# A kernel of attention and two dense layers: loads of the second phase reordered, one GpSimd wait moved, softmax sums placed after the split of g

## The edit

Four edits. In phase two, SyncE issues the resident weights of quad 7, the next tile's y and the first weights of the last layer after the slot's first refill (quad 4) in place of before it. GpSimd waits ahead of weight block 4 for the first split of g (g_split) in place of an intermediate of g (rest_done). After turn 2 of tile 0, TensorE leaves out four idle transposes (`keep_busy`). In tile 0, `normalise` (the softmax sums, reciprocals and products) of three of the bursts goes from directly behind g of block f to behind the split of g of block f, at the head of block f + 1; the last burst, and the one behind block 0, stay.

```diff
@@ SyncE
-            load_resident(7)
             store_y(NT - 1, range(KT - 1))
-            for i in range(N1, N1 + RAW):
-                load_weights(i)
             for t in range(NT):
-                if t < NT - 1:
+                if 0 < t < NT - 1:
                     sp.wait_ge(t_split, 7 * (t + 1))
                     load_y(t + 1)
                 for c, q_ in enumerate(STREAMED):
...
                             load_slot(i, STREAMED[(c + 1) % len(STREAMED)])
+                    if t == 0 and c == 0:
+                        load_resident(7)
+                        sp.wait_ge(t_split, 7)
+                        load_y(1)
+                        for i in range(N1, N1 + RAW):
+                            load_weights(i)
@@ GpSimd
                 if i == 4:
 
-                    pool.wait_ge(rest_done, 1)
+                    pool.wait_ge(g_split, 1)
@@ TensorE
-                if kt < KT - 1:
+                if kt < 2:
                     keep_busy(att_ps0[kt], 4)
@@ VectorE
                     if f >= 1:
                         split_g(t, f - 1)
+                    if first and f - 1 in bursts:
+                        normalise(t + 1, bursts[f - 1] + 1, probs[:])
...
-                    if scored_next:
+                    if scored_next and (not first or f == FB - 1):
                         normalise(*scored_next, probs[:])
```

## The program it belongs to

```python
# q, k, v: (8, 8, 576, 64); chunks of 64 tokens
scores = q_c @ k_c.T / sqrt(64)
attn = softmax(scores)
x = reshape(attn @ v_c)                          # 4608 x 512
h = x @ w_in                                     # 512 -> 2048
g = np.maximum(h, 0) + np.log1p(np.exp(-np.abs(h)))
y = g @ w_out                                    # 2048 -> 512
m = np.maximum(np.maximum(y @ w1, y @ w2), y @ w3)   # 512 -> 768
out = m @ w_out2                                 # 768 -> 512
```

## Baseline

| What | us |
| --- | --- |
| Median of three runs | 1394.59 (1394.17 to 1394.64) |
| The profiled execution's own time | 1394.33 |
| Its span | 1392.5 |
| TensorE busy, whole span | 1380.7 (99%) |
| VectorE busy | 956.4 (69%) |
| ScalarE busy | 734.8 (53%) |
| GpSimd busy | 91.4 (7%) |
| TensorE busy in 20 to 30 us | 8.80 of 10 |
| TensorE busy in 40 to 50 us | 8.90 of 10 |
| TensorE busy in 70 to 80 us | 9.13 of 10 |
| TensorE busy in 90 to 110 us | 20.00 of 20 |
| TensorE busy in 870 to 875 us | 4.24 of 5 |

### Profiler output for the unedited kernel

How to read it: one execution, slowest core, us unless ns; L and a number is a source line. 1 busy time by engine, 2 the same in 40 slices (tenths; PEclk the granted TensorE clock), 3 DMA queues, 4 the chain that set the end, 5 groups by cost and what they waited for, 6 DMA issues and landing times.

```text
span 1392.5 us, 25702 instructions
## 1 busy us (share of the span) xinstructions
PE 1380.7 (99%) x9896; PEld 1202.5 (86%) x9896; DVE 956.4 (69%) x1719; ACT 734.8 (53%) x1411; POOL 91.4 (7%) x86
## 2 busy tenths in 40 slices
PE   8999999999999999999999999999999999999999
PEld 6778888888888888888888889999999999999998
DVE  7877888878888878788886666735545464554633
ACT  5557566666666566566665765434334343334432
POOL 6960000000000000000000000200000000000000
PEclk9999999999999999999999999999999999999999
DMA  6522112121222121212110438644636355454532
GB/s 219 161 83 84 66 65 90 48 88 64 78 75 69 62 91 46 102 51 87 66 54 31 151 117 317 233 157 132 196 125 204 128 167 166 152 181 138 167 129 91
DMA packets 89834, 164.74 MB, mean 118 GB/s; under 512 B 9968, under 2 KB 10224, under 8 KB 89712
## 3 DMA queue, kind: packets, MB, share of 16 engines
q1 hardware_dynamic: 89424, 162.57, 35.0%
q10 hardware_dynamic: 288, 0.52, 0.1%
HBM read 127.66 MB, written 35.39 MB: 117 GB/s over the span
## 4 chain that ended last, share of the span: by engine, by line
PE 94%; DVE 3%; ACT 1%; DMA 1%; issue 0%; POOL 0%; POOLq 0%; DVEq 0%; ACTq 0%
PE pair L483 22%; PE pair L484 21%; PE pair L485 21%; PE pair L594 9%; PE pair L597 9%; PE pair L596 9%; PE pair L539 1%; PE pair L501 1%; DVE gsum L1117 1%; DMA res_win<-w_scratch 1%; DVE expo L1112 1%; DVE gsum L1120 0%; DVE row_max L962 0%; DVE row_sum L975 0%; PE pair L637 0%
## 5 line engine op out<-in xcount | busy, mean ns | idle before, releaser
L594 PE MATMUL pair<-t_hi,res_win 128*128 128x256 f32 x882 | 244.0, 277 | 0.8 <-DMA res_win<-w_scratch 0.8
L597 PE MATMUL pair<-t_lo,res_win 128*128 128x256 f32 x882 | 243.8, 276 | 0.0
L596 PE MATMUL pair<-t_hi,res_win 128*128 128x256 f32 x882 | 243.8, 276 | 0.0
L483 PE MATMUL pair<-x_hi,win_hi 128*128 128x512 f32 x576 | 228.8, 397 | 1.1 <-DVE gsum L1120 1.0
L483 PE MATMUL pair<-g_hi,wout_hi 128*128 128x512 f32 x576 | 224.4, 390 | 2.4 <-DVE g_lo L1016 2.4
L485 PE MATMUL pair<-x_lo,win_hi 128*128 128x512 f32 x576 | 224.6, 390 | 0.0
L484 PE MATMUL pair<-x_hi,win_lo 128*128 128x512 f32 x576 | 224.5, 390 | 0.0
L485 PE MATMUL pair<-g_lo,wout_hi 128*128 128x512 f32 x576 | 224.1, 389 | 0.0
L484 PE MATMUL pair<-g_hi,wout_lo 128*128 128x512 f32 x576 | 224.1, 389 | 0.0
L773 ACT CAST g_hi<-gsum 128x512 fp32r<-128x512 f32 x144 | 89.5, 621 | 234.3 <-DVE gsum L1120 229.7
L594 PEld LDWEIGHTS pair<-t_hi,res_win 128*128 128x128 f32 x882 | 165.6, 188 | 1.4 <-issue 0.9
(11 more groups left out here) (122 smaller groups left out, 2308.0 us busy)
## 6 DMA issues: line engine op xcount, KB each, us to landing
res_win<-w_scratch SPq DMA_DIRECT2D x273, 256.0 KB, 3.4
w_scratch<-combo SPq DMA_DIRECT2D x63, 256.0 KB, 2.0
y_scratch<-stage SPq DMA_DIRECT2D x36, 256.0 KB, 2.4
y_raw<-y_scratch SPq DMA_DIRECT2D x36, 256.0 KB, 4.2
out_dram<-stage SPq DMA_DIRECT2D x35, 256.0 KB, 2.0
q_sb<-q_dram SPq DMA_DIRECT2D x34, 256.0 KB, 3.2
v_sb<-v_dram SPq DMA_DIRECT2D x34, 256.0 KB, 3.2
k_sb<-k_dram SPq DMA_DIRECT2D x32, 256.0 KB, 3.8
```

What stands on the lines that cost most here:

```text
L483: pe.matmul(ps, w_hi, x_hi_, start=start, stop=False)
L594: pe.matmul(ps, hi, t_hi[:, i, kt], start=opens and kt == 0, stop=False, skip_group_check=True)
L596: pe.matmul(ps, lo, t_hi[:, i, kt], start=False, stop=False, skip_group_check=True)
L597: mm = pe.matmul(ps, hi, t_lo[:, i, kt], start=False, stop=kt == 1, skip_group_check=True)
```

## Expected

TensorE is busy 99% of the span, so only its idle time can be won: 0.5 + 0.8 + 0.6 = 1.9 us off 1394.59 gives 1392.7 us, 8 in 10 between 1390.4 and 1394.5.

## Measured

About level: a run takes 0.21% more time than it did.

The changed kernel takes 1397.28 us (median of 17 runs, 1396.40 to 1399.46) against 1394.64 us (17 runs, 1393.17 to 1395.46): 1.0021 times as long, 95% interval 1.0014 to 1.0027. The profiled execution spans 1395.2 us, where that of before spanned 1392.5 us.

What follows compares the result with a forecast made beforehand.

Steps and rivals of the forecast that it cites:

- the 0.8 us wait: Head of phase two: TensorE's one wait for streamed weights, removed by issuing later-needed loads behind the refill; 0.8 us won.
- The way to slower that the prediction named: Two g-bound bursts cost 0.62 us each, late weights 2 us, against 1.3 us won: 1396.5 us; slower: 0.04.
- 0.6 us for tile 0: Tile 0: gain counted from splitting g before the softmax sums, out of waits of 2.4 us and 1.0 us.
- 0.5 us for the four transposes at the start: Start: four idle transposes of 0.59 us left out, the turn behind them starts earlier; 0.5 us counted.
- GpSimd's pause: Tile 0: the longer pause leaves VectorE undisturbed a little longer and delays weight splits; no separate size given.
- The 0.62 us in which VectorE idles until g is rounded: Tile 0, each burst: VectorE idles 0.62 us until the rounding is done, which the sums used to cover.
- TensorE meeting g instead of the split: Tile 0: TensorE comes earlier to the next `hidden`, which began at 78.23, and waits there for g; no separate size.
- not to count the whole: Tile 0: only 0.6 us of 3.4 us counted, as each g follows the one before through ScalarE and VectorE.
- the weights that GpSimd splits later: GpSimd's longer pause pushes the weight splits back, without TensorE having waited for them; no cost counted.

## Afterwards

### Why the prediction was wrong

**The main cause.** The prediction was 1392.7 us, with a range of 1390.4 to 1394.5 us; 1397.28 us was measured, against 1394.64 us before. The kernel became slower because of the new place of the loads at the head of phase two: the 14 loads of quad 7, of y and of the last layer's weights (14 x 256 KB, 3.7 MB) now stand between two refills of the streamed slot. TensorE waited 4.0 us for the weights of quad 6, where before there was one wait of 0.8 us, for quad 4. With the new order as the only edit the kernel took 1399.31 us against 1394.41 us (ratio 1.0034, 1.0021 to 1.0046); with all edits but this one it took 1393.02 us. Putting only the seven loads of quad 7 back in front took the whole wait away: 1392.27 us, 0.9986 of the time before (0.9977 to 0.9995).

**The step that failed.** The prediction said that these loads are not needed until later, so that behind the refill for quad 4 they would remove the 0.8 us wait, and counted 0.8 us won. They did remove that wait, but the new order by itself lost 4.9 us. What was not asked is what they meet in their new place. SyncE issues in order, and it can send the refill of quad 4 only product by product as quad 2 uses up the slot: that took it from 861.09 to 868.9 us, with the transfers at 163 and 172 GB/s where they had run at 394 and 403. The old place used that free capacity. The new one sends 3.7 MB right after it, ahead of the refill for quad 6. In this stretch the loads landed in the order of their issue, with the transfers at 392 to 401 GB/s from 875 us on: the last of the 14 at 882.65 us and the first of quad 6 behind it at 883.32 us, when TensorE had been ready since 879.4 us.

The 0.8 us was there to be won: with quad 7's loads in front and only y and the weights behind the refill no wait was left, and the kernel took 1392.27 us, 0.75 us less than with the whole old order (1393.02 us; the intervals overlap). The way to slower that the prediction named, VectorE idle until g is rounded and weights split too late, at 1396.5 us, is not what happened, and that its number lies near the measured one is chance: with the tile-0 edits and the old order of loads the kernel took 1393.02 us, no slower than before.

**Bytes or issues.** Taking away only the bytes of quad 7's loads, or only their issues, left a wait. With the bytes cut to an eighth the refill was still issued at 875.70 us, and 2.8 us of wait remained (1395.99 us). With the seven loads made one transfer the refill was issued at 872.82 us, but took 9.85 us to land, and the wait was 4.0 us (1397.57 us). In the first of these y and the weights still stood in front too, so the late issue was not measured all by itself; nor was a kernel run with quad 7's loads behind and y and the weights in front. The Trainium skill ("DMA: Bandwidth & Descriptors", Issuing engines are not separate DMA queues) says that initiating transfers on several engines at once saves only the time that it takes to initiate them, as all transfers run on the same 16 DMA engines. No run here issues on a second engine; the run with one transfer shows the like on one, 2.9 us less issuing and a landing 0.65 us earlier.

**The clock, which was in no term.** After 4.04 us without a matmul the granted clock was 0.80 and 0.86 in the next two stretches of 5 us, and 13 matmuls started 0.22 us apart in place of 0.113 us: the 1.2 GHz level in place of 2.4, 1.45 us more. After the 0.76 us wait of before it did not fall. So 4.0 us of wait cost 5.5 us in this execution. The price varies: with quad 7's loads made one transfer the wait was 4.0 us too, and 26 matmuls ran at the lower level, 2.75 us more. The Trainium skill ("TensorE: Matmul & The Clock Gate", Part 1) gives N / 1.2 GHz from start to start at the lower level, by which 256 columns come to an estimated 0.213 us. The starts in the trace agree: 0.21 to 0.22 us.

**The start and tile 0: near in sum, wrong in parts.** The prediction counted 0.6 us for tile 0, and 0.5 us for the four transposes at the start. With all the tile-0 edits phase two begins 1.1 to 2.3 us earlier in five kernels' traces, and the one with the old load order took 1.4 us less than before (ratio 0.9992, 0.9984 to 1.0001, so not clear of noise). The sum, 1.1 us, was near, but its parts were not.

The transposes gave 0.3 us in place of 0.5: the turn behind them begins 10.97 us after VectorE's first step in place of 11.28 us, because now it waits for GpSimd, whose multiplication ends at 16.41 us. In three other kernels without the transposes it is 10.97 to 10.99 us (in a fourth a load came late), in the two others with them 11.30 us.

GpSimd's pause, which the prediction gave no price ("a little longer"), brought the second g forward by 1.33 to 1.56 us: VectorE's split of g took 0.68 us in place of 1.77 us with GpSimd still. By itself, though, the pause took only 0.4 us off the time (ratio 0.9993, 0.9984 to 1.0002). TensorE was 1.3 us earlier at 73 us, but a new wait of 0.67 us at 98.27 us, for a split that came behind the sums and took 1.78 us, lost most of it. With the sums behind the split as well that wait did not come. The Trainium skill ("SBUF — State Buffer", SBUF: two separate sides) says that an operation of VectorE with two inputs in SBUF and one of GpSimd that reads SBUF take a shared port pair by an exclusive lock, for the whole instruction. The split has two such inputs, and its two times, 0.68 us with GpSimd still and 1.77 us beside it, agree with that.

**What was right.** The 0.62 us in which VectorE idles until g is rounded, and TensorE meeting g instead of the split: its waits for the split went from 2.4 us to none, and those for g from 1.0 to 2.7 us. Both kinds together fell only from 3.4 to 2.7 us, so it was right not to count the whole. Nor did TensorE wait for the weights that GpSimd splits later in the changed kernel.

### What to carry to other kernels

A load that is "not needed yet" is not free to move later: look at what the transfers do in the stretch it leaves and in the one it enters, and which load with an earlier deadline is issued right behind its new place. In an in-order issuer, a refill that waits for its consumer step by step is a hole; what fits in front of it cost nothing here, and what is put behind it stands ahead of the next refill. Price a wait of TensorE with what the clock takes after it, and as a range: after 4.0 us it was 1.45 us in one execution and 2.75 us in another.

### What the hardware showed unexpectedly

A load's issue on SyncE took as long for an eighth of the bytes as for all (seven in 3.16 us against 3.23 us), and one transfer of seven times the bytes 0.38 us: in these runs the issue costs by the piece, the landing by the bytes ahead. A wait of 4.04 us brought TensorE's clock down for the next 2.9 us, another of 4.0 us for 5.7 us, and two waits of 1.6 and 1.2 us with six matmuls between brought it down too (granted 0.82 and 0.84), while one of 1.2 us and one of 0.76 us by themselves did not. And after that one of 0.76 us the matmuls started 0.118 us apart in place of 0.113 us for some 24 us, at a granted clock of 1.00, which nothing here explains.
